# Two levels of the chunked attention in one TensorE pass, moved gating slots, and weight loads in groups with pauses, in an RWKV attention plus MLP plus mixture-of-experts kernel

## The chip, the cores and the metric

The kernel runs on one core of a Trainium2 chip. The metric is the device time of one execution in microseconds (us). Three runs of the kernel before took 450.69, 451.70 and 452.80 us, a median of 451.7.

## The reference

Three stages follow each other: a linear attention with decay (RWKV), a squared-ReLU MLP, and a top-1 mixture of experts.

```python
# attention: B=2, H=8 heads, S=768 steps, D=48; w is the decay, u a bonus for the current step
for t in range(S):
    cur = einsum('bhd,bhe->bhde', u[None] * kt, vt)
    y[:, :, t] = einsum('bhd,bhde->bhe', rt, state + cur)
    state = wt[:, :, :, None] * state + einsum('bhd,bhe->bhde', kt, vt)
# MLP on the 1536 rows of 384: w_in 384x2048, w_out 2048x384
h = x @ w_in;  x = relu(h) ** 2 @ w_out
# experts: 8 of them, 384 -> 1024 -> 384, capacity 384 rows each
expert_idx = argmax(x @ w_gate);  gate_w = softmax probability of that expert
out[i] = gate_w[i] * (relu(x[i] @ w1[e]) @ w2[e])      # kept rows, in order of arrival
```

## The kernel before, in words

The 1536 rows are six groups (`NG`) of 256; a group is two tiles `t` of 128 steps. Every engine runs the same loop `pipeline`: iteration `i` has 16 slots (`NF`), and does in them the attention of group `i` (its first step in the last slot of the iteration before), the MLP of group `i-1` and the gating of group `i-2` or `i-3`. The engines are synchronised by semaphores alone, and each runs its instructions in the order in which they are written.

In each slot of an iteration with MLP work TensorE runs `hidden` (9 matmuls, line 753) and `project` of the slot three earlier (6 matmuls, line 767). ScalarE makes relu, square and the high part (`GH`), VectorE the low part (`GL`, line 1321). `project(s-3)` waits for the `GL` that VectorE makes in slot `s-2`.

The attention is worked out in chunks of 64 steps, by levels. Step `k` of a group has a slot from a table: `FIRST` for group 0, `LATER` for the others. Step 0 is `first_level` (line 654); steps 1 to 5 are `level` (line 672), whose stationary operand is the decayed keys (64 minus 2^k columns) and whose moving operand is the 32 right-half columns of the decayed reads `R`. It waits for `upd` (VectorE's decay of this level, line 1256) and `sel` (VectorE's masked copy of the level before out of PSUM, `select`, line 1283). Each level is 32 small matmuls for the two tiles; f32 ones leave two records each, so 64 records. They lie in the four quarters of the array: row halves by `a`, column halves by `(h + a) % 2`. After that come `next_totals` (line 1262, products of the decays), `kk_rows` (line 634), `outputs` (lines 693, 705), `state_outputs` (line 728) and `x_rows` (line 634). In group 0 the totals and one quarter of each update are GpSimd's (lines 557, 566).

Gating of a group has five parts on VectorE and TensorE: `choose`, `ranks` and `place`/`fill` stand in slots 7, 8 and 9 of iteration `g+3` (`GATE_SLOT` 23, 24, 25), for group 4 in 11 to 13 of its iteration. `dots(i, s)` spreads 16 dot products of the gate over slots 4 to 14 (line 1331).

The MLP's weights come in eight chunks of 768 KB, four buffers; each is split by ScalarE (high, `HIGH_SLOT`) and VectorE (low, line 1230, `LOW_SLOT`). The experts' weights are 32 chunks `n` (four per expert), 11 buffers (`RAW`): chunk `n` is loaded by SyncE's queue (`load_part`, line 442) as soon as chunk `n-11` has been split. SyncE issues in program order; between the chunks stand the loads of the rows of expert `e+2` (`load_rows`, line 477), which wait until the buffer is read. An expert with at most 128 rows takes `hidden_small` (line 948) and one `outputs2` (lines 980, 987), a larger one `hidden2` (line 933); which one is a branch that TensorE takes on a count read at run time. `PAGE_PAD` sets 10 semaphore increments per slot in TensorE's iteration 6, whose only use is the place of later instructions in memory.

## Time and profile before

| | before |
|---|---|
| median of 3 runs | 451.7 us |
| the profiled execution / its span | 451.77 / 450.0 us |
| TensorE matmul busy | 428.6 us (95%) |
| TensorE weight load busy | 406.7 us (90%) |
| VectorE busy | 303.2 us (67%) |
| ScalarE busy | 257.7 us (57%) |
| GpSimd busy | 63.4 us (14%) |
| mean granted TensorE clock | 0.994 |
| share of TensorE in the chain that ended last | 86% |
| share of "issue" in it (nothing in the profile was waited for) | 3% |

A matmul's busy time is modelled, so a full TensorE row means only that no gap is left between its instructions. How long a step takes is best read from the starts of what stands before and after it.

### The profile page before, as it was taken

To read this page: it belongs to the slowest core of one execution; us is meant where nothing else is said; L and a number is where in the kernel's file an instruction comes from. 1 tells how busy PE (TensorE), PEld (TensorE's weight loads), DVE (VectorE), ACT (ScalarE), POOL (GpSimd) and SP (SyncE) were. 2 spreads that over 40 slices of the span, in tenths; PEclk is the share of its full clock that TensorE was granted. 3 is DMA by queue.
4 is the path that set the end of the run, shared out by engine and by line. 5 is a ranking of instruction groups with operands and counts; after the bars stand their busy time and mean duration, and the time that the engine had idled before them with its cause. 6 is when DMAs were issued, how large, how long until landed. Compare 5 with 4: busy or idle time off the path is not lost.

```text
span 450.0 us, 14551 instructions
## 1 busy us (share of the span) xinstructions
PE 428.6 (95%) x5882; PEld 406.7 (90%) x5882; DVE 303.2 (67%) x763; ACT 257.7 (57%) x527; POOL 63.4 (14%) x88
## 2 busy tenths in 40 slices
PE   3799999999999999999999999999999899999994
PEld 3678999999999999999999999989998789999994
DVE  6797866766777767777778638568548867687510
ACT  3366766546654664466446665573638766686421
POOL 8700000000000100010001000301031323421201
PEclk9999999999999999999999999999999989999999
DMA  7837886850400131010001093613785989520001
GB/s 240 300 102 244 309 296 243 308 225 3 167 31 1 39 133 65 3 37 2 4 1 39 2 358 136 204 60 94 284 297 165 353 280 300 172 62 2 30 2 45
DMA packets 35643, 63.40 MB, mean 141 GB/s; under 512 B 3980, under 2 KB 21950, under 8 KB 35568
## 3 DMA queue, kind: packets, MB, share of 16 engines
q1 hardware_dynamic: 33120, 57.87, 37.9%
q0 software_dynamic: 2304, 4.47, 2.7%
q8 instruction: 54, 0.88, 0.8%
q14 instruction: 21, 0.17, 0.1%
q10 hardware_dynamic: 144, 0.00, 0.0%
HBM read 50.77 MB, written 14.19 MB: 144 GB/s over the span
## 4 chain that ended last, share of the span: by engine, by line
PE 86%; POOL 3%; issue 3%; ACT 2%; DVE 2%; DMA 1%; POOLq 0%; SPq 0%; DVEq 0%; ACTq 0%
PE bank L767 22%; PE bank L753 22%; PE bank L980 6%; PE bank L933 5%; PE pair L672 5%; PE pair L634 4%; PE pair L948 3%; PE bank L948 3%; PE pair L933 3%; PE bank L987 3%; PE pair L693 2%; PE pair L728 1%; DMA stage<-in_moe_w_in 1%; PE pair L705 1%; PE pair L980 1%
## 5 line engine op out<-in xcount | busy, mean ns | idle before, releaser
L753 PE MATMUL bank<-XH,W 128*128 128x256 f32 x576 | 118.7, 284 | 0.1
L767 PE MATMUL bank<-W,GH 128*128 128x384 f32 x372 | 98.3, 345 | 0.2 <-issue 0.2
L753 PEld LDWEIGHTS bank<-XH,W 128*128 128x128 f32 x576 | 94.9, 189 | 1.1 <-issue 0.4
L753 PE MATMUL bank<-XL,W 128*128 128x256 f32 x288 | 80.6, 280 | 0.0
L1321 DVE TENSOR_TENSOR GL<-GG,GH 128x256 fp32r<-128x256 f32 x96 | 40.4, 421 | 35.1 <-ACT GH L1019 34.8
L1123 ACT ACTIVATE RB<-bank 128x256 f32<-128x256 f32 x96 | 36.6, 381 | 47.6 <-PE bank L753 47.1
L767 PEld LDWEIGHTS bank<-W,GH 128*128 128x128 f32 x372 | 61.7, 188 | 1.6 <-issue 0.4
L767 PE MATMUL bank<-W,GL 128*128 128x384 f32 x186 | 62.6, 336 | 0.0
L1019 ACT ACTIVATE GH<-GG 128x256 fp32r<-128x256 f32 x96 | 40.2, 418 | 34.1 <-PE bank L767 32.3
L753 PEld LDWEIGHTS bank<-XL,W 128*128 128x128 f32 x288 | 54.3, 189 | 0.0
L1256 DVE TENSOR_TENSOR KS<-KS 128x512 f32<-128x512 f32 (+1 forms) x72 | 48.9, 680 | 7.4 <-PE pair L672 7.2
L1230 DVE TENSOR_TENSOR W<-raw,W 128x1536 fp32r<-128x1536 f32 x23 | 40.1, 1753 | 9.5 <-ACT W L1019 9.5
L1283 DVE COPY_PREDICATED AD<-mask,pair 128x256 f32<-128x256 uint32 x48 | 24.4, 508 | 25.5 <-PE pair L672 25.4
L1129 ACT ACTIVATE GG<-RB 128x256 f32<-128x256 f32 x96 | 40.0, 416 | 2.1 <-DVE GL L1321 0.2
L980 PE MATMUL bank<-W,HH 128*128 128x384 f32 x192 | 39.0, 344 | 0.0
L672 PE MATMUL pair<-KS 48*62 48x32 f32 (+4 forms) x1920 | 33.8, 221 | 3.5 <-DVE KS L1256 1.7
L672 PEld LDWEIGHTS pair<-KS 48*62 48x62 f32 (+4 forms) x1920 | 29.9, 136 | 7.8 <-DVE KS L1256 2.4
L605 POOL DMA_INDIRECT slots<-X,slot_u x8 | 8.3, 1037 | 192.4 <-DVE slot_u L1427 178.3
L767 PEld LDWEIGHTS bank<-W,GL 128*128 128x128 f32 x186 | 34.9, 188 | 0.0
L620 POOL DMA_INDIRECT out<-x2T,GT x16 | 20.0, 1251 | 99.8 <-ACT x2T L1189 98.6
L1230 DVE TENSOR_TENSOR W<-stage,W 128x1536 fp32r<-128x1536 f32 x17 | 30.0, 1771 | 5.5 <-ACT W L1019 5.5
L1019 ACT ACTIVATE W<-raw 128x1536 fp32r<-128x1536 f32 x23 | 33.5, 1480 | 0.0
(165 smaller groups left out, 733.6 us busy)
## 6 DMA issues: line engine op xcount, KB each, us to landing
raw<-in_moe_w SPq DMA_DIRECT2D x23, 768.0 KB, 7.1
stage<-in_moe_w SPq DMA_DIRECT2D x9, 768.0 KB, 8.0
KS<-in_krw SPq DMA_DIRECT2D x12, 512.0 KB, 5.2
slots<-X SPq DMA_DIRECT2D x8, 579.0 KB, 7.8
VV<-in_v SPq DMA_DIRECT2D x12, 288.0 KB, 5.5
KS<-in_krw SPq DMA_DIRECT2D x12, 256.0 KB, 5.3
stage<-in_moe_w_in SPq DMA_DIRECT2D x4, 768.0 KB, 5.9
stage<-in_moe_w_out SPq DMA_DIRECT2D x4, 768.0 KB, 5.6
```

The lines of the kernel that those rows point to most:

```text
L672: last = nc.tensor.matmul(pair[t][to:to + n, a, q * P:q * P + C // 2], x[rows, XW + c:XW + c + n], right_of(x[rows, 0:XW], c, l), start=q ...
L753: last = nc.tensor.matmul(bank[4 + f % 2][:, 0:2 * P], win[wa][:, c, f * P:(f + 1) * P], xa[:, c, :], start=n == 0, stop=n == 3 * KM - 1)
L767: last = nc.tensor.matmul(bank[6 + m][:, 0:DM], ga[(NF * g + f) % G3][:, cols], wout[wa][:, f, :], start=f == 0 and n == 0, stop=f == NF - ...
L933: last = nc.tensor.matmul(bank[HB[f % 3]][:, 0:2 * P], w1s(e, wa)[:, c, f * P:(f + 1) * P], xa[:, c, 0:2 * P], start=n == 0, stop=n == 3 * ...
L948: last = nc.tensor.matmul(bank[SMALL[m][c]][:, 0:CF], xa[:, k_, m * P:(m + 1) * P], w1s(e, wa)[:, k_, c * CF:(c + 1) * CF], start=n == 0, ...
L980: nc.tensor.matmul(y, HH[:, f, cols], w2s(e, wa)[:, f, :], start=f == 0 and wa == 0, stop=False)
L1019: return nc.scalar.activation(dst, src, ACT.Copy)
L1123: nc.scalar.activation(RB[:, :], bank[4 + f % 2][:, 0:2 * P], ACT.Relu).then_inc(relu_ready, 1)
L1129: nc.scalar.activation(GG[f % 2][:, :], RB[:, :], ACT.Square).then_inc(g_ready, 1)
L1230: return tt(parts[1], src, parts[0].bitcast(F32), ALU.subtract).then_inc(wl_ready, 1)
L1256: tt(x, x, totals_of(i, t, l, 0, q1), ALU.mult).then_inc(upd[t], 1)
L1321: tt(GL[k][:, :], GG[f % 2][:, :], GH[k][:, :].bitcast(F32), ALU.subtract).then_inc(gl_ready, 1)
```

## The change

The diff below is cut to its core. `two_levels` does levels 1 and 2 in one pass in slot 2, and levels 3 and 4 in one pass in slot 6, for groups 1 to 5: the keys are loaded once, and 96 columns stream past them, 48 of the decayed reads and 48 of reads that VectorE has decayed one level ahead (`reads_ahead`, into `MIX`). `select_pair` copies the pass's result with three masked copies in the place of two. The updates and totals stay as many as before. Gating of groups 0 to 2 moves to slots 12 to 14, its wait on `rank_used` from the fifth level to `first_level`. Group 0 shares three updates with GpSimd in the place of five. The first loads and the experts' chunks get other waits, three low splits of the MLP's weights other slots. Left out: GpSimd's making of the masks `mask4` and places of small tiles.

```diff
-    PAGE_PAD = 160
+    PAGE_PAD = 176
-    LATER = (-1, 1, 3, 5, 7, 9, 10, 11, 12, 13)
+    LATER = (-1, 2, 3, 6, 7, 9, 10, 11, 12, 13)
+    PAIRS = (1, 3)
-    LOW_SLOT = (5, 6, 7, 18, 20, 22, 26, 29)
+    LOW_SLOT = (5, 6, 7, 17, 21, 24, 26, 29)
-    GATE_SLOT = (None, None, 23, 24, 25)
+    GATE_SLOT = (None, None, 28, 29, 30)
+    THIRD_LAST = (None, None, 23, 24, 25)
+    SHARED = (2, 3, 4)
+    AFTER = (1, 2, 2, 4, 3, 5, 0, 0)
 ...
             load_first(0)
-            sp.wait_ge(upd[1], 1)
+            sp.wait_ge(upd[0], 2)
             load_first(1)
-            sp.wait_ge(upd[0], 2)
             for t in range(2):
                 load_v(0, t)
-            sp.wait_ge(upd[0], 3)
+            sp.wait_ge(upd[0], 4)
             load_first(2)
-            sp.wait_ge(upd[0], 4)
+            sp.wait_ge(upd[0], 6)
             load_tile(1, 0)
-            sp.wait_ge(upd[0], 5)
             load_first(3)
...
+            n = RAW + CH
             for e in range(NE):
-                n = CH * (e + 1) + RAW
                 for m in range(MT):
                     load_rows(e + 2, m)
-                for c in range(CH):
-                    load_part(n + c)
+                need(sp, xt2_done, MT * (e + 2) if AFTER[e] else 0)
+                for _ in range(AFTER[e]):
+                    load_part(n)
+                    n += 1
 ...
-                if l > 0:
+                if l in SHARED:
                     for t in range(2):
                         first_update(t, l)
 ...
             def first_level(i, t):
...
                 need(pe, xl_ready[t], i)
+                if t == 0:
+                    need(pe, rank_used, i - 3)
...
             def level(i, t, l):
...
                 pe.wait_ge(sel[t], NMASK * i + l)
-                if t == 0 and i >= 3 and l == NL - 1:
-                    pe.wait_ge(rank_used, i - 2)
...
+            def two_levels(i, t, l):
+                L = 1 << l
+                pe.wait_ge(ahead[t], 4 * (i - 1) + 2 * PAIRS.index(l) + 2)
+                pe.wait_ge(sel[t], NMASK * i + l)
+                x = KRW[t][i % 2]
+                apart = (2 - i % 2) * WIDTH - XW
+                n = C if (i, l) == (1, PAIRS[0]) else C - L
+                for q in range(HP):
+                    for h in range(2):
+                        for a in range(2):
+                            rows, c = slice(DP * a, DP * a + D), q * P + h * C
+                            to = half(h, a).start
+                            first = x[rows, c + L:c + L + 1]
+                            reads = bass.AP(first.tensor, first.offset,
+                                            [first.ap[0], [apart, 2], [4 * L, C // (4 * L)], [1, 3 * L]])
+                            last = nc.tensor.matmul(pair[t][to:to + n, a, q * P:q * P + 3 * C // 2],
+                                                    x[rows, XW + c:XW + c + n], reads, start=q == 0, stop=q == HP - 1)
+                last.then_inc(att[t], 2)
-                        if attn:
-                            pe.wait_ge(sel[0], NMASK * (i + 1))
                         ranks(g)
 ...
-                q1 = HP - 1 if i == 0 and l > 0 else HP
+                q1 = HP - 1 if i == 0 and l in SHARED else HP
+            def select_pair(i, t, l):
...
+                take(1, 4, 0, 0).then_inc(part_sel[t], 1)
+                dve.wait_ge(part_sel[t], done + 1)
+                take(2, 4, 1, 0).then_inc(part_sel[t], 1)
+                dve.wait_ge(part_sel[t], done + 2)
+                take(3, 4, 1, 2).then_inc(sel[t], 2)
+            def reads_ahead(i, t, l):
...
+                dve.wait_ge(upd[t], NL * i + l)
+                dve.wait_ge(tot[t], NL * i + l)
+                tt(got[:, :, 1:3, :], x[:, :, 2:4, :], td[:, :, 1:3, :].to_broadcast([P, XW // (4 * L), 2, L]),
+                   ALU.mult).then_inc(ahead[t], 1)
+                dve.wait_ge(ahead[t], done + 1)
+                tt(got[:, :, 3, :], got[:, :, 2, :], td[:, :, 1, :].to_broadcast([P, XW // (4 * L), L]),
+                   ALU.mult).then_inc(ahead[t], 1)
```

## Rows read from the trace of the kernel before

**Rows 1.** Windows of two iterations: length, busy of PE, PEld, DVE, ACT, POOL, clock, DMA share, GB/s

```profile
31.60:77.36 45.76, 44.87 (x877) 42.22 (x877) 33.36 (x68) 30.66 (x68) 0.00 (x0) 1.00 0.79 263
122.74:168.53 45.79, 45.79 (x819) 44.09 (x819) 33.97 (x111) 25.99 (x65) 2.24 (x2) 1.00 0.16 58
```

**Rows 2.** Timeline of the weight loads (PEld): start, busy, line, tiles, shapes, records

```profile
171.80 1.00 PEld L672 LDWEIGHTS pair<-KS 48*62 48x62 f32 x64
177.23 0.97 PEld L672 LDWEIGHTS pair<-KS 48*60 48x60 f32 x64
182.64 0.92 PEld L672 LDWEIGHTS pair<-KS 48*56 48x56 f32 x64
187.99 0.81 PEld L672 LDWEIGHTS pair<-KS 48*48 48x48 f32 x64
```

**Rows 3.** Timeline of the matmuls (PE) around one level

```profile
171.59 0.28 PE L753 MATMUL bank<-XH,W 128*128 128x256 f32 x1
171.80 1.11 PE L672 MATMUL pair<-KS 48*62 48x32 f32 x64
172.84 0.62 PE L767 MATMUL bank<-W,GH 128*128 128x384 f32 x2
```

**Rows 4.** Timeline of PEld: the widest small matmuls, and plain 128-column transposes

```profile
167.37 1.02 PEld L654 LDWEIGHTS pair<-KS 48*64 48x64 f32 x64 [0.25 <-issue]
150.66 0.89 PEld L634 LDWEIGHTS pair<-ident,KS 128*128 128x128 f32 x8
```

**Rows 5.** Timeline of VectorE (DVE): masked copies and a totals product, sizes in the shapes

```profile
172.52 0.73 DVE L1283 COPY_PREDICATED AD<-mask,pair 128x256 f32<-128x256 uint32 x1 [0.71 <-PE pair L672]
177.94 0.43 DVE L1283 COPY_PREDICATED AD<-mask,pair 128x256 f32<-128x256 uint32 x1 [1.93 <-PE pair L672]
170.45 0.73 DVE L1270 COPY_PREDICATED AD<-eye,pair 128x512 f32<-128x512 uint32 x1
169.18 0.41 DVE L1262 TENSOR_TENSOR KS<-KS 128x256 f32<-128x256 f32 x1
```

**Rows 6.** Timeline of VectorE: slot 14, and the last of the seven instructions of `choose`

```profile
165.72 0.43 DVE L1321 TENSOR_TENSOR GL<-GG,GH 128x256 fp32r<-128x256 f32 x1 [1.50 <-ACT GH L1019]
166.06 1.02 DVE L1316 TENSOR_TENSOR XL<-pair,XH 128x384 fp32r<-128x384 f32 x2
187.65 0.17 DVE L1380 TENSOR_TENSOR earlier<-earlier,oh 128x8 f32<-128x8 f32 x1
```

**Rows 7.** Timelines of the head: GpSimd, weight loads and SyncE's queue

```profile
11.01 1.19 POOL L566 TENSOR_TENSOR KS<-KS 128x128 f32<-128x128 f32 x2
11.54 1.72 PEld L672 LDWEIGHTS pair<-KS 48*60 48x60 f32 x64 [1.04 <-DVE KS L1256]
19.44 0.65 PEld L672 LDWEIGHTS pair<-KS 48*32 48x32 f32 x38 [1.48 <-issue]
15.55 0.80 SPq L388 DMA_DIRECT2D KS<-in_krw x2
```

**Rows 8.** Timeline of ScalarE in iteration 1

```profile
39.11 1.49 ACT L1019 ACTIVATE W<-stage 128x1536 fp32r<-128x1536 f32 x1 [3.19 <-DMA stage<-in_moe_w_in]
```

**Rows 9.** Weight loads, two pieces of the chain, and a window, at experts 2 and 3

```profile
357.66 0.19 PEld L948 LDWEIGHTS pair<-W,XH 128*128 128x128 f32 x1 [2.09 <-issue]
...
347.37 2.05 PE bank L948 x9
...
360.67 2.99 PE bank L948 x9
...
351.00:360.00 9.00, 7.20 (x38) 6.42 (x37) 8.28 (x12) 7.74 (x9) 2.27 (x2) 0.95 1.02 355
```

**Rows 10.** Last row load of SyncE, landing times of the chunks, ScalarE's split of chunk 27

```profile
399.81 0.32 SPq L477 DMA_DIRECT2D X<-slots x1
...
DMA to landing us min/median/max: 4.6/7.1/13.2
...
403.06 1.48 ACT L1019 ACTIVATE W<-raw 128x1536 fp32r<-128x1536 f32 x1
```

More of the change, by code:

```diff
@@ L224, in rwkv_moe_kernel @@
         tot = [sem(f"tot{n}") for n in range(2)]
+        ahead = [sem(f"ahead{n}") for n in range(2)]
+        part_sel = [sem(f"part_sel{n}") for n in range(2)]
         sel = [sem(f"sel{n}") for n in range(2)]
@@ L310, in gating @@
                 for x in range(5):
-                    slot = x if g == NG - 1 else (LAST_SLOT if g == NG - 2 else GATE_SLOT)[x]
+                    slot = x if g == NG - 1 else {NG - 2: LAST_SLOT, NG - 3: THIRD_LAST}.get(g, GATE_SLOT)[x]
                     if 0 <= g < NG and slot == NF * (i - 2 - g) + s:
@@ L536, in _ @@
             pool.wait_ge(cst, n_cst[0])
-            step(folded(0, 1))
+            step(folded(low.rearrange("p (l n) -> p l n", l=1), 0, 1))
             pool.wait_ge(cst, n_cst[0])
             odd = right_half(eye[:, :], 0)[:, :, 0]
-            nc.gpsimd.tensor_tensor(odd, odd, mask[:, 0, :], ALU.add).then_inc(made, 1)
+            nc.gpsimd.tensor_tensor(odd, odd, low, ALU.add).then_inc(made, 1)
             for l in range(1, NMASK):
@@ L836, in attention @@
                         first_level(n, t)
-                    elif k < NL:
+                    elif k < NL and (n == 0 or k == NL - 1):
                         level(n, t, k)
+                    elif k in PAIRS:
+                        two_levels(n, t, k)
                     elif k == NL:
@@ L1286, in select, with take @@
                     got.rearrange("p x (g j) -> p x g j", j=L)).then_inc(sel[t], 1)
+            def select_pair(i, t, l):
+                L, w = 1 << l, PAIRS.index(l)
+                done = 4 * (i - 1) + 2 * w
+                got = pair[t][:, :, :].rearrange("p a (q c) -> p (a q) c", q=HP)
+                to = AD[t][:, :, :].rearrange("p x (g b j) -> p x g (b j)", b=4, j=L)
+                m = mask4[:, w, :].bitcast(U32).rearrange("p (x g j) -> p x g j", x=1, j=3 * L)
+                def take(first, last, v, k):
+                    n = (last - first) * L
+                    return nc.vector.copy_predicated(
+                        to[:, :, :, first * L:last * L], m[:, :, :, 0:n].to_broadcast([P, H, C // (4 * L), n]),
+                        got[:, :, 3 * C // 4 * v:3 * C // 4 * (v + 1)].rearrange(
+                            "p x (g j) -> p x g j", j=3 * L)[:, :, :, k * L:k * L + n])
+                dve.wait_ge(att[t], NSTEP * i + l + 2)
+                dve.wait_ge(sel[t], NMASK * i + l)
+                if i == 1:
+                    dve.wait_ge(masked, 2)
+                take(1, 4, 0, 0).then_inc(part_sel[t], 1)
[4 more added lines that the diff above has]
+            def reads_ahead(i, t, l):
+                L, w = 1 << l, PAIRS.index(l)
+                done = 4 * (i - 1) + 2 * w
+                got = MIX[t].rearrange("p (g b j) -> p g b j", b=4, j=L)
+                x = KRW[t][i % 2][:, 0:XW].rearrange("p (g b j) -> p g b j", b=4, j=L)
+                td = totals(i, t, l).rearrange("p (g b o) -> p g b o", b=4, o=1)
+                dve.wait_ge(upd[t], NL * i + l)
[5 more added lines that the diff above has]
+                   ALU.mult).then_inc(ahead[t], 1)
             def heads(x):
@@ L1451, in step @@
                 else:
-                    if k < NMASK:
+                    if n > 0 and k in PAIRS:
+                        select_pair(n, t, k)
+                    elif n == 0 and k < NMASK:
                         select(n, t, k)
@@ L1455, in step @@
                 next_totals(n, t, k)
+                if n > 0 and k + 1 in PAIRS:
+                    reads_ahead(n, t, k + 1)
             def body(i, attn, mlp, gate):
```

44 lines of the change are left out of this document (32 added, 12 removed).

## The prediction

> **What bounds the kernel now.** I read the windows first. In an iteration of the attention with the MLP, TensorE has no gap at all: 45.79 us busy of 45.79, while VectorE has 33.97 [rows 1]. So in iterations 2 to 5 whatever shortens TensorE's own list shortens the time, until VectorE comes late. Iteration 1 is different: TensorE is busy 44.87 of 45.76 us and the DMA share is 0.79 [rows 1], because ScalarE stands 3.19 us for the load of an MLP chunk [rows 8]. The head (to about 32 us) is a chain of small steps of all engines. The experts' stage is mostly TensorE, with gaps where an expert begins; the largest is 2.09 us of "issue" at 357.66 [rows 9]. The sum is made against the profiled execution, 451.77 us with a span of 450.0; it lies 0.07 from the median, so the same differences are taken off 451.7.
>
> **Part 1, the wide passes.** What a level costs in a slot: the last matmul before it starts at 171.59, the first one after it at 172.84, and the last matmul of `hidden` would need 0.12 anyway, so 1.13 us [rows 3]. Its 64 weight loads take 1.00 [rows 2]: a level costs its loads plus 0.13. By that the four levels that fall away cost 1.13 + 1.10 + 1.05 + 0.94 = 4.22 us per group [rows 2].
>
> What takes their place is two passes of 64 records, with 62 and 56 loaded columns but 96 streamed ones. No row has such a pass. Lower bound: only the loads count, as now, so 1.00 and 0.92; with 0.13 each that is 2.18 and saves 2.04. That loads count now is seen in `first_level`: it streams 64 columns, twice as many as a level, and takes 1.02 for 64 records [rows 4]. Upper bound for overlapped streaming: `first_level` is just then bound by its stream, and 96 columns need 1.5 times as long, 1.53; two passes with 0.13 are 3.32 and save 0.90. I take a value between: the plain transposes stream 128 f32 columns in 0.89/8 = 0.11 us [rows 4], 0.87 ns a column; 96 columns are 83 ns, a quarter of it with four quarters at work 21 ns, times 64 is 1.34. With the irregular reading of the operand I take 1.40, so two passes are 3.06 and the saving is 1.16, say 1.2 us per group. Four groups (2 to 5) give **-4.8 us** (-8.2 to -3.6).
>
> The page "TensorE: Matmul & The Clock Gate" of the Trainium skill says in Part 3 that a weight load overlaps running matmuls only if it goes to another row group. Here there are two row halves only; by that rule streaming and loading of a quarter would add up, and the wider pass would be dearer. What rows say of it stands among the rivals.
>
> **Part 2, VectorE's added work.** Per tile and pair: two masked copies fall away, 0.73 + 0.43 for levels 1 and 2, 0.43 twice for levels 3 and 4 [rows 5]. Three come: 384, 256 and 128 elements. Between 0.43 for 256 and 0.73 for 512 [rows 5] the first is 0.58; the second 0.43; the third, by the 0.43 of a larger one, at most that, I take 0.3. They wait for each other's end, so 1.4 in a row against about 0.9 (0.7) of time occupied before. `reads_ahead` is 256 and 128 elements: 0.41 [rows 5] and about 0.27 with a wait between, 0.7. Together 1.1 to 1.4 per tile and pair, 4 to 5 us per group: VectorE goes from 34.0 of 45.8 to some 38.5 of 44.6. It fits as a whole. In places: `select` idled 0.71 and 1.93 us before its matmuls were there [rows 5]. In slot 2 VectorE starts when tile 0's pass is done; its two tiles take 2.1 each (copies 1.4, update 0.6, totals 0.2 less overlap) with a `GL` between (0.34), then 1.5 for tile 0 in slot 3, then the `GL` that `project(2)` in slot 5 needs: 6.5 us after the start. TensorE is there after 0.7 + 1.06 + 2.1 + 2.1 + 1.05 = 7.0. Margin 0.5 us. In slots 6 to 10 the last update is due with `kk_rows`, margin about zero. I price small stalls at **+0.3 us** in all (0 to 4).
>
> The gating parts: seven small instructions of 0.17 for `choose` [rows 6], about 1.3 us, into slot 12 ahead of `state`, whose result TensorE wants 1 us later than it comes; six for values and `place` (1.2) into the 1.50 us that VectorE waits for ScalarE in slot 14 [rows 6]; five of `fill` (0.8) ahead of `x_low`, which moves from 166.06 to 166.9, tile 1 done at 167.9 [rows 6]. `first_level` begins at 167.37 [rows 4] and needs tile 1 0.6 later. Margin about zero, in two iterations only; that is in the 0.3. The new wait on `rank_used` in `first_level` has `project(13)` to slot 0's `hidden` behind it, but its event is about 2 us old then. The scatter of GpSimd moves with it, 5 slots later; its rows' buffer is written again two slots into the next iteration, over 8 us later.
>
> **Part 3, iteration 1.** ScalarE waits for a load until 39.11 [rows 8] and everything after follows; the first pair's saving is lost in that wait. After it VectorE is behind with three splits of 1.7 us; one of them moves before the wait (slot 1, where it idles) and one two slots later, which gives back about what the pairs add. I count **0** (-1.2 to +1.5).
>
> **Part 4, the head.** Level 1's quarter on GpSimd falls away: two instructions of together 1.19 us from 11.01, for which TensorE's level 2 stands 1.04 us till 11.54 [rows 7]; I take the length of one of the two, **-0.6** (-1.0 to 0); VectorE's own part gets 0.1 longer. Then TensorE stops amid level 5 for 1.48 us of "issue" [rows 7], while the loads issued from 15.55 on run [rows 7]; with the new waits these come after that level. In the iteration with DMA share 0.16 no such gap shows [rows 1]. I expect the gap to shrink by 0.9: **-0.9** (-1.3 to +0.5, if the loads then come late for ScalarE).
>
> **Part 5, the experts' loads.** Before expert 3 TensorE stands 2.09 us for "issue" while the DMA share is 1.02; the granted clock then falls (mean 0.95 of 2.4 GHz in that window), and a half of line 948's pass takes 2.99 in the place of 2.05 [rows 9], twice. The new order issues 4 chunks in the place of 11 between 341 and 362 us, the last two of them only after that moment. If the gap shrinks to about 1 us as at the other experts, that is -1.1, and the clock stays for -1.9: **-3.0** (-3.0 to 0).
>
> The page "Runtime: NRT & Kernel Launch" of the Trainium skill (Instruction fetch mechanics) has that instructions come by DMA, that following them is hidden, and that a taken branch whose target isn't at hand stalls. It would put the gap here, at a branch, under the loads. By it `PAGE_PAD` matters too.
>
> Against that stands the late end of the list: chunks 27 to 31 come after the rows of expert 7, so after 399.81 + 0.32 [rows 10]. A chunk lands 4.6 us after its issue at the least, 7.1 in the median [rows 10]; with little else running I take 4.7: 404.9. ScalarE splits it at 403.06 [rows 10] in the middle of expert 6's relus. The split comes 1.8 later, with it relu 3 and its low part (407.1), for which `hidden2`'s f = 6 waits, due at 406.0: **+1.2** (0 to +4 at the median landing). Chunks 15 to 26 come 5 us or more before their split. `PAGE_PAD`: the 10 increments cost nothing visible beside queued matmuls, nor will 11; the moved places of branches may be worth 1 us either way.
>
> **The sum.** -4.8 + 0.3 + 0 - 0.6 - 0.9 - 3.0 + 1.2 = -7.8, so 443.9; I say **444.0 us**.
>
> **The rivals.** (a) The gaps of "issue" don't follow the loads: the other gaps of rows 7 and 9 stay. For it: the share of DMA was as high at many places without a gap. Then parts 4 and 5 lose 0.9 and 3.0: 447.9. (b) Load and stream of a quarter add up. Each record then gets 64 columns more than now, by the transposes' 0.87 ns [rows 4] and four quarters 14 ns, 0.9 us per pass: 2.03 and 1.95 with the 0.13, saving 0.24 per group: 447.8. Against it: `first_level` is no dearer than a level with half its stream [rows 2, 4]. By the skill's rule above this is the outcome. (c) The other side: VectorE becomes the bound. Place: the chain of three masked copies in slots 2 and 6, which meets narrow runs of 2 elements, where 256 elements took 0.73 and not 0.43 [rows 5]. I count 1.31 for the three. At 0.7 each they are 2.1, so 0.8 more per tile and pass, 3.2 per group, against a margin of 0.5 and a saving of 1.2: +1.5 per group in five, with the -3.3 of the other parts 451.7 + 7.5 - 3.3 = 456. It makes the kernel slower than before from about 0.64 per copy. A mild form (0.55 each, 1.3 more per group) takes most of the saving only: 448.5. (d) The last chunks land late (7.1 or more) and TensorE's pause makes the clock fall as at 357: 444 + 2.4 + 1.9 = 448.3.
>
> **How the numbers follow.** Chances: forecast 0.52 (440 to 446.5), (a) 0.15, (b) 0.08, mild (c) 0.10, (d) 0.07, full (c) 0.06, rest 0.02. The lower end takes the wide pass at its load bound (-3.4) and some of iteration 1 (-1.2): 439.5. The upper end reaches over (a), (b), mild (c) and (d): 449.5. About 0.5% (2.3 us) is what a measurement can tell from no change; below 449.4 lies all but full (c) and the tails of (a) to (d): faster 0.85, same 0.08, slower 0.07.
>
> **What would show it.** The 64 records of line `two_levels` take 1.3 to 1.5 us; over 1.9 is (b). An iteration of groups 2 to 5 takes 44.6 in the place of 45.8, with TensorE still full; gaps before `project` or `kk_rows` with VectorE as their releaser are (c). Level 2 of group 0 waits less, the gap at 19.44 shrinks. Line 948 takes 2.05 per half for all small experts; ScalarE waits for a load amid expert 6. The prediction is wrong if iterations don't shorten, or if a gap of "issue" with a slow clock stands elsewhere among the experts.

## The result and the profile after

The changed kernel takes 461.3 us (median of four runs, 458.1 to 462.8) against 451.6 beside it: ratio 1.020, 95% interval 1.015 to 1.026. Forecast were 444.0 us and a range of 439.5 to 449.5. It is slower by 9.7 us, where a gain of 7.7 was expected.

The page of the changed kernel: span, busy times, the engines' shares of the chain that ended last.

```profile
span 456.4 us, 13354 instructions
PE 429.1 (94%) x5242; PEld 406.0 (89%) x5242; DVE 328.6 (72%) x823; ACT 256.4 (56%) x527; POOL 66.5 (15%) x90
PE 77%; DVE 11%; DMA 4%; issue 4%; ACT 2%; POOLq 0%; SPq 0%; POOL 0%; DVEq 0%; ACTq 0%
```

VectorE has 25 us more than before, as forecast (4 to 5 per group), and stands in the chain with 11% where it had 2. TensorE has the same busy time in 6 us more span. The windows show where: the six iterations one by one, each from its first `hidden` matmul to the next iteration's, the sixth to its last `project` (columns as in [rows 1]).

```profile
35.15:79.88 44.73, 42.44 (x721) 40.00 (x716) 37.33 (x79) 29.93 (x66) 0.00 (x0) 1.00 0.78 268
79.88:124.34 44.46, 44.39 (x709) 42.65 (x702) 36.55 (x106) 25.63 (x64) 0.00 (x0) 1.00 0.51 180
124.34:171.48 47.14, 45.83 (x697) 43.59 (x691) 39.38 (x124) 25.79 (x65) 2.42 (x2) 1.00 0.19 67
171.48:220.06 48.58, 47.34 (x707) 45.15 (x706) 39.56 (x125) 25.87 (x65) 1.95 (x2) 0.97 0.04 14
220.06:264.15 44.09, 43.66 (x647) 42.24 (x643) 37.20 (x120) 24.42 (x62) 0.97 (x1) 1.00 0.01 4
264.15:303.34 39.19, 38.80 (x270) 37.95 (x270) 21.98 (x89) 22.85 (x56) 5.98 (x6) 1.00 0.64 217
```

Iteration 2 is 44.46 us. The forecast was 44.6, but it started from the 45.8 of iteration 3 [rows 1]; measured in the same way, the kernel before takes 45.4 in iteration 2, so the drop is 0.9 where 1.2 was forecast. Iterations 3 and 4, with the same attention work, are 47.1 and 48.6. They alone have GpSimd instructions in slots in which `first_level` runs. The table reads all profiles in this way (us; experts 1 to 3 are the three small ones together; for each kernel, "before" beside it on the same chip was 451.6 to 453.8).

| kernel | median | ratio to before | head | it. 1 | 2 | 3 | 4 | 5 | 6 | experts 1-3 | expert 6 |
|---|---|---|---|---|---|---|---|---|---|---|---|
| before | 451.7 | | 32.3 | 45.0 | 45.4 | 45.8 | 45.8 | 44.6 | 38.3 | 37.1 | 18.1 |
| after | 461.3 | 1.020 | 35.2 | 44.7 | 44.5 | 47.1 | 48.6 | 44.1 | 39.2 | 32.6 | 22.9 |
| a_gate_back | 464.9 | 1.025 | 35.3 | 45.3 | 44.4 | 50.4 | 49.2 | 48.6 | 38.3 | 32.1 | 24.4 |
| a_loads_back | 458.8 | 1.014 | 35.5 | 45.3 | 44.4 | 47.1 | 48.6 | 45.6 | 39.2 | 35.8 | 18.1 |
| a_scatter_later | 460.6 | 1.014 | 36.0 | 46.5 | 44.5 | 45.2 | 45.3 | 44.1 | 44.6 | 35.7 | 20.4 |
| b_scatter_first | 455.5 | 1.005 | 35.8 | 44.8 | 45.4 | 46.6 | 45.8 | 44.6 | 40.1 | 36.7 | 18.0 |
| b_scatter_hdone | 457.5 | 1.011 | 32.7 | 44.8 | 45.7 | 48.3 | 47.7 | 44.6 | 39.4 | 36.1 | 18.1 |
| a_six | 455.8 | 1.005 | 36.4 | 44.7 | 44.5 | 47.1 | 46.9 | 44.1 | 39.1 | 32.3 | 18.1 |
| a_scatter_two_six | 450.5 | 0.994 | 35.6 | 45.2 | 44.5 | 45.1 | 45.1 | 44.1 | 39.2 | 32.1 | 19.6 |
| a_head_back | 458.0 | 1.012 | 31.1 | 44.8 | 44.5 | 47.0 | 47.3 | 45.4 | 39.2 | 32.0 | 22.3 |
| a_two_six_head | 447.3 | 0.989 | 32.6 | 45.2 | 44.5 | 45.1 | 45.2 | 44.1 | 40.1 | 32.1 | 18.1 |
| b_head_new | 453.7 | 1.000 | 33.5 | 48.3 | 45.7 | 46.3 | 45.9 | 44.7 | 38.3 | 35.7 | 18.1 |
| b_loads_six | 452.1 | 0.999 | 34.4 | 44.9 | 45.4 | 46.3 | 45.9 | 44.7 | 38.2 | 32.0 | 18.1 |
| a_two_six_head_pad | 449.4 | 0.992 | 34.2 | 46.3 | 44.5 | 45.1 | 45.2 | 44.1 | 39.2 | 32.1 | 18.1 |
| b_rest | 458.5 | 1.011 | 32.9 | 45.1 | 45.7 | 46.6 | 49.7 | 46.6 | 39.2 | 32.3 | 18.1 |
| a_two_six_again | 450.7 | 0.993 | 34.3 | 46.0 | 44.5 | 45.1 | 45.2 | 44.1 | 39.1 | 32.5 | 18.1 |
| a_two_six_head_again | 447.9 | 0.987 | 33.2 | 44.7 | 44.4 | 45.2 | 45.2 | 44.1 | 39.5 | 32.0 | 18.1 |
| a_head_quiet | 450.1 | 0.992 | 35.2 | 45.3 | 44.4 | 45.1 | 45.2 | 44.1 | 39.4 | 32.1 | 18.1 |

The half width of the ratios' intervals is 0.003 to 0.007. A kernel that begins with a_ is the changed one with an edit, with b_ the one before with an edit. In the profiles, what is lost is +2.8 in the head, +1.4 and +2.8 in iterations 3 and 4, +0.9 in iteration 6 and +4.8 at expert 6; what is won is 1.7 in iterations 1, 2 and 5 and 4.6 at experts 1 to 3. That makes the 6.4 us of the spans. The medians lie 9.7 apart: the profiled execution is the shortest of the changed kernel (458.1, mean clock 0.991), the other three had mean clocks of 0.978 to 0.985. Where those three have their stretches at half clock isn't known.

The wide pass itself, in iteration 3: the matmul before it, the pass, the next matmul, its weight loads (PE, then PEld), and the loads of the second pass.

```profile
129.58 0.28 PE L797 MATMUL bank<-XH,W 128*128 128x256 f32 x1
129.79 1.55 PE L719 MATMUL pair<-KS 48*62 48x96 f32 x64
131.27 0.62 PE L811 MATMUL bank<-W,GH 128*128 128x384 f32 x2
129.79 1.36 PEld L719 LDWEIGHTS pair<-KS 48*62 48x62 f32 x64
140.19 1.35 PEld L719 LDWEIGHTS pair<-KS 48*56 48x56 f32 x64
```

Against [rows 2, 3]: 64 loads take 1.36 in the place of 1.00, and from the matmul before to the one after it is 1.69 in the place of 1.25. So the pass costs 1.57 where a level cost 1.13. A level's time followed the number of loaded columns (1.00, 0.97, 0.92 and 0.81 for 62, 60, 56 and 48 [rows 2]); that of the wide pass doesn't, 62 and 56 columns take the same, so it is its stream that counts. From the start of each instruction to the start of the next, the five levels of a group take 4.55 us in the kernel before, and the two passes and the one level left 3.64: the passes save 0.9 us per group.

### The profile page after: what moved, and what is told of

Read it like the earlier page. It is cut to its first block, busy times and chain, and to the rows that moved or that the text cites. A ratio compares the mean times of both kernels' runs of the same rounds, so it can differ in the third digit from the quotient of the medians.

```text
span 456.4 us, 13354 instructions
## 1 busy us (share of the span) xinstructions
PE 429.1 (94%) x5242; PEld 406.0 (89%) x5242; DVE 328.6 (72%) x823; ACT 256.4 (56%) x527; POOL 66.5 (15%) x90
## 4 chain that ended last, share of the span: by engine, by line
PE 77%; DVE 11%; DMA 4%; issue 4%; ACT 2%; POOLq 0%; SPq 0%; POOL 0%; DVEq 0%; ACTq 0%
PE bank L811 18%; PE bank L797 17%; PE bank L1024 6%; PE bank L977 4%; PE pair L660 3%; PE bank L1031 3%; DVE KS L1302 3%; PE pair L992 3%; PE bank L992 3%; DVE AD L1344 3%; PE pair L977 2%; PE pair L719 2%; PE pair L682 2%; PE pair L698 2%; DMA slots<-X,slot_u 2%
## 5 line engine op out<-in xcount | busy, mean ns | idle before, releaser
L1167 ACT ACTIVATE RB<-bank 128x256 f32<-128x256 f32 x96 | 36.4, 379 | 40.6 <-PE bank L797 39.7
L1063 ACT ACTIVATE GH<-GG 128x256 fp32r<-128x256 f32 x96 | 40.2, 418 | 19.6 <-PE bank L811 17.2
L1274 DVE TENSOR_TENSOR W<-raw,W 128x1536 fp32r<-128x1536 f32 x23 | 40.1, 1753 | 9.6 <-ACT W L1063 9.6
L1344 DVE COPY_PREDICATED AD<-mask,pair 128x384 f32<-128x384 uint32 (+2 forms) x60 | 29.4, 490 | 11.7 <-PE pair L719 8.5
L1024 PEld LDWEIGHTS bank<-W,HH 128*128 128x128 f32 x192 | 33.2, 188 | 0.0
L1063 ACT ACTIVATE W<-stage 128x1536 fp32r<-128x1536 f32 x17 | 25.1, 1479 | 9.7 <-DMA stage<-in_moe_w_in 4.9
```

The source lines that it names most:

```text
L1024: nc.tensor.matmul(y, HH[:, f, cols], w2s(e, wa)[:, f, :], start=f == 0 and wa == 0, stop=False)
L1063: return nc.scalar.activation(dst, src, ACT.Copy)
L1167: nc.scalar.activation(RB[:, :], bank[4 + f % 2][:, 0:2 * P], ACT.Relu).then_inc(relu_ready, 1)
L1274: return tt(parts[1], src, parts[0].bitcast(F32), ALU.subtract).then_inc(wl_ready, 1)
L1344: return nc.vector.copy_predicated(to[:, :, :, first * L:last * L], m[:, :, :, 0:n].to_broadcast([P, H, C // (4 * L), n]), got[:, :, 3 * C ...
```

## The experiments

### Which part loses: one part undone at a time

**a_gate_back**: the changed kernel with the gating of groups 0 to 2 in its old slots 7 to 9.

```diff
-    GATE_SLOT = (None, None, 28, 29, 30)
+    GATE_SLOT = (None, None, 23, 24, 25)
...
             def first_level(i, t):
...
-                if t == 0:
-                    need(pe, rank_used, i - 3)
...
             def level(i, t, l):
...
+                if t == 0 and i >= 3 and l == NL - 1:
+                    pe.wait_ge(rank_used, i - 2)
...
+                        if attn:
+                            pe.wait_ge(sel[0], NMASK * (i + 1))
                         ranks(g)
```

> The changed kernel with the gating of groups 0 to 2 back in slots 7 to 9 and its waits as before, all else changed. Theory S (GpSimd's scatter, moved with the gating, runs beside first_level, starves TensorE of its 64 small matmuls, 3.1 and 2.0 us in two iterations, and lets the clock fall, 1.5 us; and the scatter of group 2 comes late for a row copy in iteration 6, 0.7 us): first_level is whole again, iterations 3 and 4 take about 44.3 us in the place of 47.1 and 48.6, the median falls by 6 to 8 us from 461.3 to about 454. Theory V (VectorE's added work is the bound): iterations 3 and 4 stay over 46.5 us, time within 2 us of 461.3, since VectorE does as much as before.

464.9 us, 1.025 (1.020 to 1.030): not cheaper than the changed kernel. `first_level` is whole again (1.02 us at 174.33), as theory S has it; neither theory had what else happened. VectorE, then TensorE, in slot 9 of iteration 3:

```profile
151.04 0.17 DVE L1482 TENSOR_REDUCE small<-ex 128x2 f32<-128x16 f32 x1
151.93 0.17 DVE L1499 TENSOR_REDUCE small<-pr 128x2 f32<-128x16 f32 x1
152.24 1.08 PE L698 MATMUL pair<-KS 48*32 48x32 f32 x64 [2.27 <-DVE small L1499]
```

Level 5 waits 2.27 us for VectorE's read of the ranks, in iterations 4 and 5 too, and the clock behind it falls (a mean of 0.54 from 151 to 156 us). Here the copies of the second pass end at 145.7, and `choose`, two pairs of updates and the gate values stand in a queue until 152. With wide passes the gating can't stay in slots 7 to 9 without this price, and VectorE as the bound (rival c) is real when it doesn't move.

**a_loads_back**: the changed kernel with the experts' loads as before (four chunks behind each pair of row loads, no waits).

```diff
-            n = RAW + CH
             for e in range(NE):
+                n = CH * (e + 1) + RAW
...
-                need(sp, xt2_done, MT * (e + 2) if AFTER[e] else 0)
-                for _ in range(AFTER[e]):
-                    load_part(n)
-                    n += 1
+                for c in range(CH):
+                    load_part(n + c)
```

> The changed kernel with the experts' chunks loaded as soon as a buffer is free, as before. Theory L (chunk 27, issued after the rows of expert 7, costs 4.8 us at expert 6, and the pauses gain 4.4 us at experts 1 to 3): experts 5 and 6 take 28.6 us in the place of 33.3, experts 1 to 3 take 37 in the place of 32.6, time about 461. If the pauses don't cause the gain, experts 1 to 3 stay at 33 and the time falls to 456.5.

458.8 us, 1.014 (1.008 to 1.019). Expert 6 is back at 18.1, experts 1 to 3 back at 35.8 with the gap before expert 3. Both effects of the new order are there, 4.8 us lost and 3.2 gained. About 461 us was expected and 458.8 came; the intervals of the two ratios overlap. In the changed kernel, SyncE, ScalarE and TensorE at expert 6, and then a window behind them:

```profile
401.83 4.34 SPq L449 DMA_DIRECT2D raw<-in_moe_w  x5
408.57 1.48 ACT L1063 ACTIVATE W<-raw 128x1536 fp32r<-128x1536 f32 x1 [3.79 <-DMA raw<-in_moe_w]
410.83 0.29 PEld L977 LDWEIGHTS bank<-XH,W 128*128 128x128 f32 x1 [3.45 <-DVE HL L1632]
```

```profile
412.00:416.00 4.00, 4.00 (x27) 4.00 (x26) 2.55 (x6) 1.83 (x4) 0.00 (x0) 0.79 0.89 315
```

The first of the last five chunks, number 27, is issued at 401.83 and there at 408.57, 6.7 us later; TensorE stands 3.45, and the clock afterwards has a mean of 0.79 of 2.4 GHz, so part of it runs at 1.2.

### Is it GpSimd's scatter beside the small matmuls?

In the changed kernel, weight loads of `first_level` at the end of iteration 3, and GpSimd:

```profile
168.33 0.81 PEld L682 LDWEIGHTS pair<-KS 48*64 48x64 f32 x45 [0.45 <-issue]
169.57 0.21 PEld L682 LDWEIGHTS pair<-KS 48*64 48x64 f32 x4 [0.44 <-issue]
170.31 0.22 PEld L682 LDWEIGHTS pair<-KS 48*64 48x64 f32 x5 [0.54 <-issue]
171.08 0.30 PEld L682 LDWEIGHTS pair<-KS 48*64 48x64 f32 x10 [0.55 <-issue]
168.25 1.18 POOL L631 DMA_INDIRECT slots<-X,slot_u  x1 [142.28 <-DVE slot_u L1513]
169.74 1.23 POOL L631 DMA_INDIRECT slots<-X,slot_u  x1 [0.30 <-issue]
```

The 64 records that took 1.02 in one piece [rows 4] come in four pieces with waits for nothing that the profile shows, and the whole takes 3.05. Three windows behind it and one around the same place of iteration 4:

```profile
171.00:172.00 1.00, 0.94 (x13) 0.83 (x13) 0.83 (x2) 0.00 (x0) 0.00 (x0) 0.69 0.58 222
172.00:174.00 2.00, 2.00 (x11) 2.00 (x10) 1.86 (x6) 0.20 (x1) 0.00 (x0) 0.50 0.08 28
174.00:176.00 2.00, 2.00 (x13) 2.00 (x12) 1.86 (x5) 1.03 (x3) 0.00 (x0) 0.80 0.00 0
217.00:220.00 3.00, 1.93 (x64) 1.54 (x64) 2.06 (x7) 0.41 (x1) 1.80 (x2) 1.00 0.33 118
```

After the gaps the clock falls to its lower level (0.50) and costs again. In iteration 4 the pieces are there with a DMA share of only 0.33, so a full DMA is not what makes them; b_rest below narrows it further.

**a_scatter_later**: the changed kernel, with GpSimd waiting ahead of the scatters of groups 0 to 2 until `project(14)`. **b_scatter_first**: the kernel before with the same wait at 13.

```diff
                         pool.wait_ge(slot_ready, g + 1)
+                        if g < 3:
+                            pool.wait_ge(y_step, NF * (g + 2) + 14)
```

> The changed kernel with gating in slots 12 to 14, but GpSimd's scatter of groups 0 to 2 held until project(13) of the next slot is done, so that it runs beside large matmuls in slots 0 and 1. Theory S: first_level takes about 1.2 us again in iterations 3 and 4, as with the gating back, 5 to 7 us less than 461.3. Theory G (the stop in first_level comes from the gating's place, from TensorE's new wait or from its instruction fetch at that address, not from the scatter): the pieces of 4 and 5 matmuls with 0.4 us between them stay, time about 461.

> The kernel before with one wait added on GpSimd: the scatters of groups 0 to 2 start when project(12) is done, so beside first_level. Nothing else is moved. Theory S: first_level of two iterations falls into pieces, 2 to 3 us each, the clock may fall after it, 451.6 + 4 to 8 = 456 to 460. Theory G: 451.6 within 0.5.

a_scatter_later takes 460.6 us, 1.014 (1.009 to 1.020), where 5 to 7 us less than 461.3 was expected. Iterations 3 and 4 are 45.2 and 45.3, `first_level` is whole (1.05): the pieces go with the scatter. But iteration 6 loses 5 us: the scatter of group 2 is now so late that its source is not free when ScalarE wants to write the next rows. GpSimd, then ScalarE:

```profile
266.10 0.98 POOL L633 DMA_INDIRECT slots<-X,slot_u  x1 [0.30 <-issue]
271.71 0.49 ACT L1065 ACTIVATE X<-bank 128x384 f32<-128x384 f32 x1 [4.16 <-DMA slots<-X,slot_u]
```

b_scatter_first takes 455.5 us, 1.005 (1.001 to 1.008), but doesn't answer: its scatter began at 172.6, when `first_level` was over and had stayed whole. (What made it 2.5 us slower than before isn't known; its profile has a head of 35.8.) So the wait was moved to the semaphore of `hidden`.

**b_scatter_hdone**:

```diff
+                        if g < 3:
+                            pool.wait_ge(h_done, NF * (g + 3))
```

> The kernel before with one wait more: GpSimd starts the scatter of groups 0 to 2 only when hidden of slot 15 of that iteration is done, so beside first_level, where the changed kernel has it. The gating itself stays in slots 7 to 9. The earlier form of this run (a hold until project 13) started the scatter after first_level and left it whole (1.16 us). Theory S, that the scatter beside first_level slows TensorE's intake of small instructions: in iterations 3, 4 and 5 first_level of 64 records falls into pieces with gaps of issue of 0.3 to 0.4 us, each of these iterations 1 to 3 us longer, the whole 455 to 459 us against 452 to 453. Rival V, that the loss of iterations 3 and 4 is VectorE's work or the wide passes: first_level stays at 1.05 to 1.16, iterations 45.4 to 45.8, the whole within 1 us of before, up to 2 more for a late row load in iteration 6.

457.5 us, 1.011 (1.004 to 1.017), iterations 3 and 4 at 48.3 and 47.7, with no wide pass in the kernel. TensorE's weight loads and GpSimd:

```profile
168.27 0.83 PEld L656 LDWEIGHTS pair<-KS 48*64 48x64 f32 x44 [0.25 <-issue]
169.64 0.19 PEld L656 LDWEIGHTS pair<-KS 48*64 48x64 f32 x3 [0.54 <-issue]
170.35 0.22 PEld L656 LDWEIGHTS pair<-KS 48*64 48x64 f32 x5 [0.52 <-issue]
171.07 0.33 PEld L656 LDWEIGHTS pair<-KS 48*64 48x64 f32 x12 [0.50 <-issue]
168.35 1.15 POOL L607 DMA_INDIRECT slots<-X,slot_u  x1 [144.90 <-issue]
169.81 0.98 POOL L607 DMA_INDIRECT slots<-X,slot_u  x1 [0.31 <-issue]
```

The same pieces at the same times: the second one starts 1.3 us after the scatter in either kernel. This is shown: the scatter beside `first_level` costs about 2 us in an iteration, with wide passes or without. Iteration 5 kept its 44.6: the scatter of group 2 meets no `first_level`, because iteration 6 has no attention.

### Repairs, one after the other

**a_six**: chunk 27 a batch earlier. **a_scatter_two_six**: with it, the hold for groups 0 and 1 alone.

```diff
-    AFTER = (1, 2, 2, 4, 3, 5, 0, 0)
+    AFTER = (1, 2, 2, 4, 4, 4, 0, 0)
```

```diff
+                        if g < 2:
+                            pool.wait_ge(y_step, NF * (g + 2) + 14)
```

> The changed kernel with one chunk of the experts' weights, number 27, issued a batch earlier (batches 1 2 2 4 4 4 in the place of 1 2 2 4 3 5): so it stands ahead of the wait on the rows of expert 7, not behind it. Theory L, that this one chunk's late landing costs expert 6 its 4.8 us (22.85 for 18.05): expert 6 at 18.0 to 18.6, the small experts 1 to 3 still 32.5 to 33 us together, the whole 453 to 455. Rival, that other chunks behind it are late just the same, or that what made experts 1 to 3 short was chance: expert 6 over 20 or experts 1 to 3 over 35, the whole 457 to 459.

> The kernel of the run before with GpSimd's scatter of groups 0 and 1 (not 2) held until project 14 of its iteration, so out of first_level's time; the scatter of group 2 meets no first_level and is not held. Theory S: iterations 3 and 4 at 44.6 to 45.3 in the place of 47.1 and 48.6, iteration 6 as in the changed kernel (39.2), the whole 4 to 5 us under the run with the chunk alone: 448 to 450. Rival, that the held scatter costs elsewhere what it saves (a row load, slot 0 of the next iteration): within 1.5 us of the run with the chunk alone.

455.8 us, 1.005 (1.001 to 1.009), and 450.5 us, 0.994 (0.991 to 0.997). Expert 6 is at 18.1 with experts 1 to 3 still at 32.3; the chunk was worth 1.5% of the time, 6.8 us, of which the profiles show 4.8 at expert 6. The whole is 0.8 over its range. The hold is worth another 1.1%, 5.2 us of medians, 3.8 of them in iterations 3 and 4 of the profiles, which are now 45.1. The earlier chunk has a price of its own, in a_scatter_two_six (PEld, then a window):

```profile
397.84 0.19 PEld L979 LDWEIGHTS bank<-XH,W 128*128 128x128 f32 x1 [2.07 <-issue]
398.00:402.00 4.00, 4.00 (x22) 4.00 (x23) 0.50 (x2) 0.59 (x2) 2.79 (x3) 0.57 0.88 253
```

A gap of 2.07 us of "issue" now stands before expert 6, with a slow clock behind it; that is why expert 6 took 19.6 here. For the changed kernel the prediction named just this as a sign that it is wrong. All nine profiles with batches 1 2 2 4 4 4 have a gap there, 0.34 to 2.07 us, and the other nine at most 0.1; expert 5, to which the table doesn't give a column, takes 10.7 to 12.4 us with it and 10.5 without.

**a_head_back**: the changed kernel with the head's loads at their old waits. **a_two_six_head**: the same edit on a_scatter_two_six. **b_head_new**: the kernel before with the new waits.

```diff
-            sp.wait_ge(upd[0], 2)
+            sp.wait_ge(upd[1], 1)
             load_first(1)
+            sp.wait_ge(upd[0], 2)
...
-            sp.wait_ge(upd[0], 4)
+            sp.wait_ge(upd[0], 3)
             load_first(2)
-            sp.wait_ge(upd[0], 6)
+            sp.wait_ge(upd[0], 4)
             load_tile(1, 0)
+            sp.wait_ge(upd[0], 5)
             load_first(3)
```

> The changed kernel with the loads of the head waiting for the updates that they waited for before. Theory H, that the new waits of the loads make the head longer (35.2 us to the first hidden matmul against 32.3 in the profile before): head back at 32 to 33 us, the whole 455 to 456 us. Rival, that the gap of 2 us at line 749 varies from run to run whatever the waits (the kernel with one scatter wait more, the same code up to 150 us, showed a head of 35.8): head 34 to 36, the whole 458 to 461, within 1 us of the changed kernel.

> The changed kernel with three repairs: chunk 27 a batch earlier, the scatters of groups 0 and 1 held until project 14, and the loads of the head at the waits that they had before. The kernel with the first two took 450.5 us with a head of 35.6. Theory H, that the new waits of the loads lengthen the head (35.2 to 36.4 us in six profiles with them, 31.1, 32.3, 32.7 and 35.8 in four with the old ones): head 31 to 33, the whole 446 to 448. Rival, that the head's gaps vary whatever the waits: head 34 to 36, the whole 450 to 451.

> The kernel before with the new waits of the loads in the head alone. Theory H: the gap of issue moves from level 5 (1.35 to 1.7 us) to the head's line 705 behind it, where it is 2 us, the head is 35 to 36 us in the place of 32.3, the whole 455 to 457 against 453. Rival: head 32 to 33, the whole within 1 us of before.

458.0 us, 1.012 (1.005 to 1.019), with a head of 31.1; 447.3 us, 0.989 (0.985 to 0.994), with a head of 32.6; 453.7 us, 1.000 (0.997 to 1.003) with a head of 33.5 and an iteration 1 of 48.3. The second fits theory H. The first has its head but a time between the two theories, and the intervals of its ratio and the changed kernel's overlap. The third doesn't fit: its profile is 4.5 us late at the start of iteration 2, in part by a slow clock (a mean of 0.57 from 44 to 48 us), its median not at all.

**a_two_six_head_pad**: `PAGE_PAD = 160` in a_two_six_head.

> The first kernel of this call with PAGE_PAD at 160 in the place of 176, so with 10 increments per slot in iteration 6 and all later instructions of TensorE 16 places earlier. If the places of the branches matter: a gap of issue of 1 to 2 us at other experts than in the first kernel, the whole 1 to 4 us away from it. If they don't: within 0.7 us of it.

449.4 us, 0.992 (0.987 to 0.996) beside 447.3: 2.1 us dearer, with overlapping intervals. Its profile differs in the head (34.2) and iteration 1 (46.3, with a mean clock of 0.57 from 45 to 49 us), long before the padding, and has no new gap among the experts. Not settled.

**b_loads_six**: the kernel before with the experts' chunks in batches, as in a_six.

> The kernel before with the experts' chunks in batches with waits (1 2 2 4 4 4) and nothing else. Theory of part 5, that the burst of chunk loads makes the gap of issue before expert 3: no gap over 1 us and no half clock there, experts 1 to 3 at 32 to 33 us together in the place of 37.1, expert 6 at 18.0, the whole 448 to 450 against 453. Rival, that the gap was set by the places of the code, which are others in the changed kernel: experts 1 to 3 over 35 us, the whole 452 to 454.

452.1 us, 0.999 (0.995 to 1.003). Its window over the place of the gap in [rows 9]:

```profile
351.00:360.00 9.00, 9.00 (x53) 7.82 (x52) 7.94 (x12) 8.21 (x11) 2.81 (x3) 1.00 0.66 211
```

No gap, full clock, a DMA share of 0.66: experts 1 to 3 take 32.0 in the place of 37.1. TensorE's program is the same, so it is the order of the loads that made the gap before expert 3, though one kernel with batches, a_scatter_later, has it too (2.31 us). Yet the median is only 0.5 lower; the ten runs lie between 447.9 and 454.5. The profile loses part of the 5.1 us again (head +2.1, iteration 3 +0.5, expert 5 +0.2), and where the slower runs spend the time no profile shows. In thirteen profiles with batches these experts take 32.0 to 32.6 in twelve (35.7 in a_scatter_later), in five with the old order 35.7 to 37.1.

### Last four: the head, and the wide passes alone

**a_two_six_again** and **a_two_six_head_again** are a_scatter_two_six and a_two_six_head once more, on one chip. **a_head_quiet** is the first of them with one load later, **b_rest** the kernel before with all but the wide passes: gating in slots 12 to 14, hold, batches, `PAGE_PAD = 176`. The diff is that of a_head_quiet against a_two_six_again.

```diff
             load_tile(1, 0)
-            load_first(3)
             sp.wait_ge(kn_ready[0], 1)
             load_tile(1, 1)
+            load_first(3)
```

> The changed kernel with chunk 27 a batch earlier and scatters 0 and 1 held, head as in the changed kernel: beside the next run on the same chip it prices the new waits of the head. Theory H: head 35 to 36 us, the whole 2 to 3.5 over the next run. Rival (the head varies): the two within 1 us.

> The same with the head's old waits. Theory H: head 31 to 34, the whole 446.5 to 448. Rival: within 1 us of the run before, 449 to 451.

> As a_two_six_again, with the load of the fourth MLP chunk moved behind the tiles of group 1, so that it is not on the way when TensorE reaches line 749. Theory H as transfers in flight that delay TensorE's instructions: the gap of 2 us at about 26 us falls to under 0.9, the head to 33 to 34, and iteration 1 pays for the later chunk or not: the whole 448 to 451. Rival, that the gap belongs to the place in the code: it stays at about 2 us, head 35 to 36.

> The kernel before with all that the repaired changed kernel (447.3 us) has, except the wide passes and what belongs to them (two_levels, select_pair, reads_ahead, masks, places of the low splits, SHARED): gating in slots 12 to 14, scatters 0 and 1 held, chunks in batches 1 2 2 4 4 4, PAGE_PAD 176, head as before. Theory W, that the wide passes save 0.7 to 1.3 us in each of iterations 2 to 5 as the trace of the changed kernel shows, less some in iteration 1: iterations 2 to 5 here 45.4 to 45.9 against 44.5 to 45.1, the whole 449.5 to 451. Rival, that the passes save nothing and the loads and the head make the gain: 447 to 448.

450.7 us (0.993, 0.990 to 0.996) with the new waits, 447.9 (0.987, 0.983 to 0.990) with the old: 2.8 us, after 3.2 between a_scatter_two_six and a_two_six_head. The head of the first is 34.3, under the 35 to 36 expected. TensorE in the head, first with the new waits, then with the old:

```profile
18.52 0.78 PE L700 MATMUL pair<-KS 48*32 48x32 f32 x38 [0.59 <-issue]
25.72 0.92 PE L751 MATMUL pair<-VV,KS 64*64 64x48 f32 x49 [1.86 <-issue]
```

```profile
17.18 0.65 PE L702 MATMUL pair<-KS 48*32 48x32 f32 x32 [0.17 <-DVE KS L1306]
23.70 1.54 PE L753 MATMUL pair<-VV,KS 64*64 64x48 f32 x49 [0.64 <-issue]
```

At the start of iteration 2 the nine profiles with new waits stand at 79.9 to 82.5 us (mean 80.9), the nine with old ones at 76.0 to 80.6 (mean 78.3). The late gap, in the second half of `outputs`, is 1.25 to 2.21 us in all nine with new waits and at most 0.84 in seven with old ones; but b_scatter_first and b_loads_six have 1.65 and 1.69 with the old waits, so the waits aren't its only cause. a_head_quiet (450.1, 0.992) kept its gap (1.66 at 25.66). But it wasn't the test that I meant: `kn_ready` came early, the load was issued at 22.3 in the place of 20.5, and the DMA share between 24 and 26 us was 0.88. Whether the gap follows the transfers or the place in the code stays open. That the waits cost the repaired kernel some 3 us rests on two pairs that agree, with intervals that just touch (0.990 to 0.996 and 0.983 to 0.990 in the pair on one chip); in the kernel before they cost nothing that the median shows.

b_rest takes 458.5 us, 1.011 (1.008 to 1.015), against 447.9, and lies 7.5 us over all that was expected: the wide passes look worth 10 us. They are not. Without them a level stands in slot 1, where the held scatter now falls (PEld, then POOL):

```profile
173.59 0.83 PEld L679 LDWEIGHTS pair<-KS 48*62 48x62 f32 x46
174.95 0.23 PEld L679 LDWEIGHTS pair<-KS 48*62 48x62 f32 x6 [0.54 <-issue]
175.71 0.22 PEld L679 LDWEIGHTS pair<-KS 48*62 48x62 f32 x6 [0.53 <-issue]
176.48 0.22 PEld L679 LDWEIGHTS pair<-KS 48*62 48x62 f32 x6 [0.55 <-issue]
173.66 1.16 POOL L612 DMA_INDIRECT slots<-X,slot_u  x1 [150.09 <-issue]
```

Another pass of small matmuls, the same pieces: the scatter's effect isn't one of `first_level`. Iterations 4 and 5 pay for it (49.7 and 46.6 for 45.8 and 44.6). And it isn't one of transfers: a window around the first of these gaps, with the DMA share and GB/s at its end, has none.

```profile
174.20:175.30 1.10, 0.65 (x23) 0.44 (x16) 0.00 (x0) 0.41 (x1) 0.80 (x2) 1.00 0.00 0
```

No DMA packet of any queue, of data or of instructions, starts between 173.5 and 175.3 us. So the first piece breaks off while GpSimd executes its scatter instructions (0.80 us busy in this window) and before their data move; what in that execution TensorE feels isn't shown. The clean comparison for the passes is iteration 2, which has neither gating nor scatter: 44.4 to 44.5 in all kernels with wide passes, 45.7 in b_rest and 45.4 in the kernel before, so 0.9 to 1.3 us per group, of which 0.9 is seen in the instructions themselves.

## Why the prediction was wrong, point by point

**The wide pass: the mechanism right, the saving too large.** The 64 loads take 1.36 where 1.40 was taken, and the pass is bound by its stream. But 0.9 us per group is saved where 1.2 was taken: with the scatter held, iterations 2 to 5 are 0.9, 0.7, 0.7 and 0.5 shorter than in the kernel before, 2.8 us for the 4.5 of parts 1 and 2. Iterations 3 to 5 lose the rest of the 0.9 to waits for VectorE and to the moved gating; how it divides isn't shown. Rival (b), load and stream adding up, would have been 2.03 per pass; it falls. The rule quoted from the Trainium skill ("TensorE: Matmul & The Clock Gate", Part 3) is that loads overlap running matmuls only in another row group. The trace doesn't agree for this form: six loaded columns fewer leave the pass at 1.35, where they took 0.08 off a level.

**VectorE's added work: right in size.** The three copies take 0.66, 0.44 and 0.37 in the mean, together 1.74 and 1.46 in slots 2 and 6 where 1.4 was taken; its busy time rose by 25 us. The weight loads before `project` wait 0.3 to 0.6 us in an iteration, against 0.3 priced in all. Rival (c) needed 0.64 per copy and didn't come; its mild form (0.55) has its copies in slot 2 (0.58 in the mean), but not its 1.3 us per group. a_gate_back shows how near it was.

**The gating's move: the first wrong step.** The prediction says that the scatter "moves with it, 5 slots later", asks only whether its buffer is written again in time, and prices it at nothing. What it came to lie beside was not asked: `first_level`, 64 small matmuls. The price by b_scatter_hdone is 2.5 and 1.9 us in iterations 3 and 4, by the hold 5.2 us of the whole. Its second cost is the missing margin in iteration 6: the transfer of group 2 ends 7.8 us after its issue at 264.43, with the experts' first loads beside it, and ScalarE waits 0.9. So ScalarE wanted the buffer 6.9 us after the issue: "over 8 us later" was too much as a distance, and the prediction gave the transfer no length to set against it. The Trainium skill ("Perfetto Trace Analysis", DMA Instruction — SWDGE) says that such an instruction's shown end is that of its descriptors, not of the data; the trace agrees: 0.97 us of busy GpSimd, 7.8 until released.

**Iteration 1: right** (44.7 for 45.0 in the profile, forecast 0; the other kernels with wide passes have 44.7 to 46.5).

**The head: wrong in sign.** The gap at level 5 shrank (1.35 to 0.58, forecast 0.9 less) and `kk_rows` began 0.8 us earlier. But the step "I expect the gap to shrink" took the gap as gone, where a longer one stood 7 us later. The -0.6 for level 1's quarter isn't seen either: level 5 begins at 17.41 in the place of 17.46. Forecast were -0.9 for the waits; they cost the repaired kernel about +3.

**The experts' loads: the gain right, the cost too small.** Experts 1 to 3 gained 4.6 in the profile (forecast 3.0). Chunk 27 cost 4.8 for the 1.2 taken. The step that failed is "a chunk lands 4.6 us after its issue at the least ... with little else running I take 4.7": as the first of five it took 6.7. It was issued 1.7 us later than counted too, but so was everything: ScalarE, free at 404.8 in the place of 403.06, stood 3.8 us where 1.8 was counted, and the 2.0 between them is the landing. Rival (d) had the mechanism, the late landing and then the clock, at 4.3 on top of the 1.2, where 3.6 came; its chance of 0.07 was too low, for the row with the median of 7.1 stood in [rows 10].

**The sum.** Taken from the kernels, not from one profile: the ratio goes from 1.020 to 1.005 with the chunk, to 0.994 or 0.993 with the scatter held, to 0.989 or 0.987 with the old head. That is 446 to 447 us in terms of the 451.7 before, beside the forecast's 444.0. Three costs of what moved along (6.8, 5.2 and 2.8 us by the ratios and medians, each uncertain by 1 to 2) stand where the forecast had +1.2, 0 and -0.9: that is 14.5 of the 17.3 us between forecast and measurement, and the smaller saving of the passes is 1.7 more. a_two_six_head is the best kernel of the study, faster than both.

**What stays open.** Why a scatter breaks small matmuls into pieces; what makes the gap in the head; what makes the gap before expert 6; why b_loads_six and b_head_new show in the profile what their medians don't; what `PAGE_PAD` does. That iterations 3 and 4 stay at 45.1 where iteration 2 takes 44.5 is mostly the gating itself: the kernel before has 45.8 and 45.4.

## What to carry to other kernels

When a step moves, look at what its DMAs will lie beside, not only at what they wait for: the same scatter showed no gap beside large matmuls and cost 2 us beside small ones. A load whose user is near is better priced by the median landing of its batch than by the least, and the clock behind the stall belongs to the price (0.79 in the mean after the 3.45 us here). When a forecast gap is to go away, say where the stream that it held back meets the next one.

## What the runs showed of the hardware

An indirect DMA issued by GpSimd slows TensorE's taking in of small matmuls: after some 45 records come pieces of 3 to 12, 0.7 to 0.8 us apart, while the two scatters run; six kernels (the changed one, a_loads_back, a_six, a_head_back, b_scatter_hdone, b_rest), two kinds of pass, the same figures, with DMA shares from 0.33 to 0.95 in the changed kernel and 0.00 in b_rest. Where only the last 0.3 to 0.4 us of a scatter lay beside a small pass (`outputs` in the kernel before, the wide pass in the kernels with the hold), no gap showed; with some 45 records going through first, that is no evidence against it. It wasn't tried with a smaller scatter.

The page of the changed kernel lists the fetching of instructions as queues of their own:

```profile
q8 instruction: 49, 0.80, 0.7%
q14 instruction: 22, 0.18, 0.1%
```

49 packets for 0.80 MB are 16 KB each, which is the size of a block that the Trainium skill ("Runtime: NRT & Kernel Launch", Instruction fetch mechanics) gives. In the head of the changed kernel one such packet starts at about 23.7 us and takes 0.97, in full DMA traffic, and the gap of 1.93 lies from 24.2 to 26.1. In the kernel before one starts at 17.2 and the gap is from 18.1 to 19.4. That is a coincidence of times, not a proof: other packets like these stand without a gap behind them.
